# Spectral mixing and two dense layers: the first values of the 128-point transforms copied inside SBUF, and the first of these transforms placed ahead of the ninth 47-point tile

### Which function is being tuned?

```python
X = np.fft.rfft(x, axis=1)                 # x: 2 x 3008 x 256
Yr = Xr @ w_r - Xi @ w_i + b_r             # mixing, 256 x 256 matrices
Yi = Xr @ w_i + Xi @ w_r + b_i
Yr = np.sign(Yr) * np.maximum(np.abs(Yr) - 0.01, 0.0)   # and Yi alike
y = np.fft.irfft(Yr + 1j * Yi, n=3008, axis=1)          # 6016 tokens of 256
h = y @ moe_w_in                           # 256 x 2048
y = (np.maximum(h, 0.0) + moe_alpha * np.minimum(h, 0.0)) @ moe_w_out
h = y @ moe2_w_in
out = np.where(h >= 1, h, np.where(h <= -1, 0.0, (h + 1) ** 2 / 4)) @ moe2_w_out
```

### What was edited?

The values of the first two groups (`zt[0]`, groups 0 and 1) no longer come from `slots_scratch` in DRAM but straight from `a_sb`, in four DMAs of 64 KB, two issued by SyncE and two by ScalarE; each waits for eight copied tiles. All stores stay. On SyncE's queue the matrices of the second pair are issued ahead of the wait for the stores. On ScalarE's queue the two DMAs stand ahead of the load of tile nine's input. On TensorE `forward(0)` and one idle product of 512 columns go ahead of tile nine; the idle products behind tile eight go from 6 of 512 columns to 3 of 512 and one of 256, those behind tile nine (one of 512) and those behind `forward(0)` (512 and 256) are dropped.

```diff
-WAIT_PRODUCTS = {TILES_PER_BATCH - 1: 6 * (512,), TILES_PER_BATCH: (512,)}
-FORWARD_PRODUCTS = (512, 256)
+WAIT_PRODUCTS = {TILES_PER_BATCH - 1: 3 * (512,) + (256,)}
+FORWARD_PRODUCTS = (512,)
...
+        def first_values(eng, c):
+
+            eng.wait_ge(a_left, TILES_PER_BATCH)
+            eng.wait_ge(a_right, TILES_PER_BATCH)
+            for g in range(2):
+                place = QUARTER * c + SLOT_PLACES[2 * g]
+                slots = a_sb[place:place + 5:4, 0:TILES_PER_BATCH, :].rearrange("s q (j d) -> s (q j) d", d=D)
+                eng.dma_start(zt[0][c:P:2, g, :], slots).then_inc(zt_first_in, 16)
...
-            def load_first_values(half):
-                groups = slice(2 * half, 2 * half + 2)
+            def load_second_values():
                 for c in range(2):
-                    sp.dma_start(zt[0][c:P:2, groups, :], az_quads[0][0, c, 0, :, groups, :])\
-                      .then_inc(zt_in[0] if half else zt_first_in, 16)
+                    sp.dma_start(zt[0][c:P:2, 2:4, :], az_quads[0][0, c, 0, :, 2:4, :]).then_inc(zt_in[0], 16)
...
+            first_values(sp, 0)
+            load_matrices(1)
             sp.wait_ge(a_stored[0][0], 16 * (TILES_PER_BATCH // 2 - 1))
             sp.wait_ge(a_last_stored, 16)
-            load_first_values(0)
-            load_matrices(1)
-            load_first_values(1)
+            load_second_values()
             load_values(1, (0,))
...
                 if t == TILES_PER_BATCH - 1:
                     store_a(act, t - 1, 0)
+                    first_values(act, 1)
                     load_x(act, TILES_PER_BATCH)
...
                 if p == 0:
-                    pe.wait_ge(zt_first_in, 32)
+                    pe.wait_ge(zt_first_in, 64)
...
             for t in range(FIRST_TILES):
+                if t == TILES_PER_BATCH:
+                    forward(0)
+                    idle_products(FORWARD_PRODUCTS)
                 real47(t, [a_bank[(2 * t + h) % 4] for h in range(HALVES)], t - 1)
                 idle_products(WAIT_PRODUCTS.get(t, ()))
             for p in range(PAIRS):
-                forward(p)
-                if p == 0:
-                    idle_products(FORWARD_PRODUCTS)
+                if p:
+                    forward(p)
```

### What did one profiled run look like?

The page is one execution under the profiler, slowest core; times in us unless marked ns, Lnnn a source line. Parts: engine busy times, 40 slices in busy tenths (PEclk is TensorE's granted clock), DMA queues, the critical chain, the costliest instruction groups (busy, mean ns, idle before and its releaser), DMA issues.

```text
span 1163.4 us, 20900 instructions
## 1 busy us (share of the span) xinstructions
PE 1155.2 (99%) x6982; PEld 1118.3 (96%) x6982; DVE 879.6 (76%) x1583; ACT 868.5 (75%) x1881; POOL 685.3 (59%) x714
## 2 busy tenths in 40 slices
PE   8999999999999999999999999999999999999998
PEld 3788899999999999999999999999999999999998
DVE  4777777677777777777778787878788787878765
ACT  3567777777776777777767788888888887878776
POOL 0027557676666666666556566665656575757553
PEclk9999999999999999999999999999999999999999
DMA  9989312012020211102005400000000000000000
GB/s 318 380 284 278 110 29 68 28 59 78 29 68 29 75 52 64 42 29 68 19 33 199 167 2 1 28 1 28 1 28 1 27 2 27 1 28 1 18 11 28
DMA packets 41164, 79.69 MB, mean 68 GB/s; under 512 B 4576, under 2 KB 20960, under 8 KB 40288
## 3 DMA queue, kind: packets, MB, share of 16 engines
q1 hardware_dynamic: 38480, 68.52, 17.6%
q10 hardware_dynamic: 2576, 9.82, 2.2%
HBM read 48.05 MB, written 30.28 MB: 67 GB/s over the span
## 4 chain that ended last, share of the span: by engine, by line
PE 67%; DVE 0%; issue 0%
PE bank L1396 36%; PE bank L1304 31%; PE bank L1289 1%; DVE u L1062 0%; DVE y_tile L1116 0%
## 5 line engine op out<-in xcount | busy, mean ns | idle before, releaser
L578 POOL TENSOR_TENSOR g_lo<-g_sb,g_hi 128x376 fp32r<-128x376 f32 x510 | 506.8, 1005 | 363.6 <-ACT g_hi L861 362.9
L1396 PE MATMUL bank<-g_hi,w_out_lo 128*128 128x376 f32 x1024 | 342.9, 335 | 0.0
L1396 PE MATMUL bank<-g_hi,w_out_hi 128*128 128x376 f32 x1024 | 342.4, 334 | 0.0
L1304 PE MATMUL bank<-xc_hi,w_in_hi 128*128 128x376 f32 x896 | 302.4, 338 | 0.0
L1304 PE MATMUL bank<-xc_hi,w_in_lo 128*128 128x376 f32 x896 | 300.3, 335 | 0.0
L1304 PE MATMUL bank<-xc_lo,w_in_hi 128*128 128x376 f32 x896 | 298.6, 333 | 0.0
L861 ACT ACTIVATE g_hi<-g_sb 128x376 fp32r<-128x376 f32 x512 | 261.1, 510 | 46.2 <-DVE g_sb L1094 28.8
L1396 PE MATMUL bank<-g_lo,w_out_hi 128*128 128x376 f32 x1024 | 259.8, 335 | 0.0
L1396 PEld LDWEIGHTS bank<-g_hi,w_out_hi 128*128 128x128 f32 x1024 | 192.5, 188 | 0.8
L1396 PEld LDWEIGHTS bank<-g_hi,w_out_lo 128*128 128x128 f32 x1024 | 192.3, 188 | 0.0
L1396 PEld LDWEIGHTS bank<-g_lo,w_out_hi 128*128 128x128 f32 x1024 | 184.7, 188 | 0.0
(11 more groups left out here) (94 smaller groups left out, 1454.8 us busy)
## 6 DMA issues: line engine op xcount, KB each, us to landing
gc<-group_consts SPq DMA_DIRECT2D x24, 256.0 KB, 5.0
slots_scratch<-a_sb ACTq DMA_DIRECT2D x24, 256.0 KB, 5.4
inverse_scratch<-v_sb SPq DMA_DIRECT2D x24, 256.0 KB, 3.9
ut<-inverse_scratch SPq DMA_DIRECT2D x16, 384.0 KB, 4.7
out<-y_tile SPq DMA_DIRECT2D x30, 188.0 KB, 1.9
zt<-slots_scratch SPq DMA_DIRECT2D x21, 256.0 KB, 4.9
x_sb<-x SPq DMA_DIRECT2D x10, 512.0 KB, 8.8
prep_raw<-wpack SPq DMA_DIRECT2D x16, 256.0 KB, 2.6
```

The lines of the kernel that those rows point to most:

```text
L578: pool.tensor_tensor(g_lo[kind][:, :], g_sb[n % 3][:, :], g_hi[kind][:, :].bitcast(f32), ALU.subtract)\
L1304: done = pe.matmul(bank_of[:, 0:N], w_part[:, fp, w * P:(w + 1) * P], x_part[q % 2][:, xs, :], start=first and n == 0, stop=last_one and n ...
L1396: last = pe.matmul(acc_bank[k][c][:, 0:N], w[:, fp, upper * D + c * P:upper * D + (c + 1) * P], g_part[kind][:, :], start=first and n == 0 ...
```

### How long did it take before?

| | before |
|---|---|
| time, median of 3 runs | 1165.72 us (1165.65 to 1165.76) |
| span of the profiled execution | 1163.4 us |
| TensorE matmuls busy | 1155.2 us (99%) |
| VectorE / ScalarE / GpSimd busy | 76% / 75% / 59% |
| granted TensorE clock, mean | 1.000 |
| chain that ended last | TensorE 67%, of it line 1396 36% and line 1304 31% |
| DMA, share of 16 engines, 18 to 26 us | 0.51 to 1.14 in stretches of 1 us |

### What was expected?

TensorE was taken as the bound, busy for 99% of the span. The first mix starting near 25.2 us, not 26.39 us, saves 1.2 us, expected to be kept: 1165.7 - 1.2 = 1164.5 us, range 1162.9 to 1166.3 us.

### Did it help?

The kernel now needs 0.69% more time.

| | before | after |
|---|---|---|
| time, median of 5 runs each | 1165.76 us (1165.65 to 1166.24) | 1173.88 us (1173.72 to 1174.66) |
| ratio to before | | 1.0069, interval 1.0057 to 1.0081 |
| span of the profiled execution | 1163.4 us | 1172.8 us |
| granted clock, mean | 1.000 | 0.996 |
| HBM read | 48.05 MB | 47.79 MB |

The kernel became 8.1 us slower, outside the range of 1162.9 to 1166.3 us. The 0.26 MB less read from DRAM are the values that now come out of SBUF.

A forecast was written before the change was run, and what follows sets the result against it.

The forecast's parts named there:

- The sum: At the first forward transform: last copy issued near 17.4 us, 3.0 us transfer plus some loss, start about 20.6 us.
- Tile nine's input: Load on ScalarE's queue, predicted to be issued about 1.1 us later, so tile nine runs near 21.8 us.
- The order: ScalarE still copies tile nine before splitting the first transform; split predicted near 23.5 us, against about 23.7 us before.
- The strongest way to slower: Few-partition reads, late tile nine input, TensorE idle over 2 us, clock lost: mix 1 us later, 1166.8 us; slower chance 0.08.
- The point that held: At the first mix: the predicted 1.2 us gain is kept to the end, since TensorE is full behind it.
- the hand-over: Passage from the 47-point tiles to the 128-point transforms, ahead of TensorE's steady work; predicted to save 1.2 us.

### Why was the prediction wrong?

**What makes the result.** The main cause of the 8.1 us is that each of the four copies inside SBUF has a source of two partitions as its outermost dimension and goes over about two of the sixteen DMA engines. With the copies alone, and TensorE's order and idle products of before, the kernel took 1174.67 us against 1165.67 us, the whole loss. With each copy cut in two, so that 32 rows stand outermost, the first forward transform, which needs these same bytes, started at 21.81 us, not 27.14 us, and the ratio to before fell from 1.0069 to 1.0030. And with the old loads from DRAM merely given a source of two blocks outermost, TensorE's order untouched, the kernel took 1171.63 us against 1165.67 us. In the trace the DMA engines' busy share between 18.6 and 20.2 us, when almost only the copies moved, was 0.142, that is 2.3 of 16, at 47 ns a packet. Two things come with it: transfers issued behind the copies are late as well (tile nine's input took 9.4 us to land, not 3.8), and TensorE, idle for 7.9 us, falls to half its clock until after 32 us. With the wait filled by idle products the clock stayed whole and the time was 1171.74 us, so about 2.6 us of the 8.1 are the clock.

**The step that failed.** The sum put the first forward transform at 20.6 us, "with the 3.0 us that a transfer of such values took plus some loss to crowded DMA engines": the landing of the copies was taken from a load of the same values whose source has 64 rows outermost. From the end of the last issue to the transform it was 7.9 us (19.25 to 27.14 us), where it was 2.5 us in the kernel before. At first the engines were not crowded but idle, 14% busy from 18.6 to 20.2 us. Copies of the same bytes cut so that 32 rows stand outermost landed in 2.8 us, so the 3.0 us would have served for them. A smaller part of the miss is the issue: the last copy was to be issued near 17.4 us; the four issues were over only at 19.25 us, 0.7 us of it peculiar to this execution. What the transfers took here went with their shape, not with their bytes. The shape was in the diff: `place:place + 5:4` is a slice of two partitions.

**Tile nine's input.** It was said to be issued 1.1 us later; it was issued 2.5 us later (19.29 against 16.76 us, 0.7 us of it because the eighth tile was copied later in this execution). The two issues ahead of it took 1.77 us, and it then took 9.4 us to land. That what stands behind narrow copies lands late was not thought of. With the copies but the old order TensorE waited 7.74 us for this input, before it needed the copies.

**The order.** It was said that ScalarE's split would stand where it was, near 23.5 us. That needed the first forward transform at 20.6 us. With values from DRAM and only the new order and fewer idle products the kernel took 1170.96 us against 1166.16 us, 4.8 us more: TensorE, with fewer idle products and without tile nine, waits 3.88 us for the values, tile nine waits behind the forward transform (25.31 us, not 20.67), the clock falls to 0.56, and the values of the second pair, whose issue stands behind the copy of tile nine, come late for the third transform. With the late copies this cost does not show: the copies alone cost 9.0 us and both together 8.1 us, with intervals that overlap, and not 13.8 us. The costs do not add, probably because tile nine's input is late anyway. But the new order could not have been free, as the prediction had it, even with copies that land in time.

**The strongest way to slower**, with a chance of 0.08, was the right kind of mechanism, reads of few partitions and a clock lost in a wait of over 2 us, but was priced at one microsecond of delay, and reads of few partitions were not the reason: from the same partitions, with 32 rows outermost, the values were there at 21.81 us. The wait was 7.9 us and the first mix 8.9 us late, not 1.

**The point that held.** What the hand-over gains or loses is kept to the end: the first mix came 8.9 us later, the fourth forward transform 9.2 us, the span was 9.4 us longer. So the sum rested above all on one number, the landing of the copies, and that one was wrong.

**What stays open.** The copies cut in two, with the new order, still cost 3.5 us. The trace puts this to tile nine behind the forward transform (24.71 us), to the clock (0.50 from 24 to 26 us) and to the late values of the second pair (a wait of 2.15 us); no run separated these, and whether such copies would gain with the old order, or with idle products through the wait, was not tried. Nor were the new order and the fewer idle products, which cost 4.8 us together, tried one by one. How much of the copies' 7.9 us is two engines alone and how much is sharing them with other transfers is only estimated: at the 44 GB/s measured while they ran almost alone, the 0.26 MB would have taken about 6 us from their start.

### What carries over to other kernels?

Before a transfer is moved or given a new source, look at the outermost dimension of both sides: here one of two rows meant about two busy DMA engines (0.142 of 16), however many rows came behind it, and what was queued behind it landed 4.6 to 5.8 us later than before. A latency from a row of the profile is safe only for a transfer of the same shape. And where an engine's stream starts with idle work that bridges a wait, taking idle work away and moving a step forward are a bet on one landing time: if it is missed by a few microseconds, the lower clock is paid on top (2.6 us here).

### What did the runs show of the hardware that was not expected?

- A transfer on few engines delays those issued behind it on its queue: a 512 KB load behind the copies landed in 9.4 us (3.8 us in the kernel before, 4.2 us with the copies cut in two), 256 KB of matrices in 7.7 us (3.1 and 3.3 us). Behind the loads from DRAM with two blocks outermost, which SyncE issued, 256 KB of matrices took 8.9 us, while 256 KB issued by ScalarE landed in 3.9 us (3.6 us before).
- Copies with 32 rows of one partition outermost kept the engines 74% busy and moved 112 GB/s, those with two partitions outermost 14% and 44 GB/s (both between 18.6 and 20.2 us): 5.2 times the busy time gave 2.5 times the rate. A packet of 1 KB took 108 ns in the mean in the first and 52 ns in the second, by the packet records; the cause is not shown.
- TensorE, idle from 19.3 us, kept its clock at 1.00 until 22 us, was at 0.55 in the mean from 22 to 24 us and at 0.50 behind that; after work began at 27.14 us it was still at 0.50 up to 32 us. In the kernel with the new order alone and fewer idle products a wait of 3.88 us was followed by 0.56 in the stretch behind it.
- Written as 2 x 32 rows that lie one behind the other in DRAM, a load of 64 rows ran as before (ratio 0.9998); with two blocks that lie apart the kernel took 1171.63 us against 1165.67 us. That the first two dimensions are merged before the instruction is made is inferred from this pair, not seen.
